# Moving the first tile's low part to VectorE and reordering VectorE's work between routing and experts

**Trace summary.** How to read it: one execution, slowest core, us unless ns; L and a number is a source line. 1 busy time by engine, 2 the same in 40 slices (tenths; PEclk the granted TensorE clock), 3 DMA queues, 4 the chain that set the end, 5 groups by cost and what they waited for, 6 DMA issues and landing times.

```text
span 898.4 us, 19131 instructions
## 1 busy us (share of the span) xinstructions
PE 874.8 (97%) x6829; PEld 788.9 (88%) x6830; DVE 555.3 (62%) x822; ACT 433.4 (48%) x794; POOL 300.5 (33%) x265
## 2 busy tenths in 40 slices
PE   7999999989999999999999999999999999999997
PEld 5788888868788888888888899999999999999997
DVE  4677777768902699950280045552568898878882
ACT  5455555552444343444334556665666744343330
POOL 5577776643643445643353210000000011111111
PEclk9999999999999999999999999999999999999999
DMA  5355555514812577643110038645467545343421
GB/s 156 109 167 151 154 154 156 137 44 148 277 68 70 173 243 254 217 131 103 47 60 33 24 84 209 168 128 137 126 183 208 162 135 175 119 141 118 136 76 48
DMA packets 127445, 122.01 MB, mean 136 GB/s; under 512 B 35808, under 2 KB 102496, under 8 KB 127392
## 3 DMA queue, kind: packets, MB, share of 16 engines
q1 hardware_dynamic: 119680, 103.09, 39.3%
q0 software_dynamic: 3504, 11.28, 4.0%
q10 hardware_dynamic: 4208, 6.93, 2.1%
HBM read 86.39 MB, written 34.88 MB: 135 GB/s over the span
## 4 chain that ended last, share of the span: by engine, by line
PE 89%; DVE 4%; SPq 3%; DMA 1%; issue 1%; ACT 0%; POOL 0%; POOLq 0%; DVEq 0%; ACTq 0%
PE bank L713 23%; PE bank L715 22%; PE bank L714 22%; PE bank L787 4%; PE bank L727 3%; PE bank L741 3%; PE bank L922 2%; PE bank L708 2%; PE bank L768 2%; PE bank L892 1%; PE bank L761 1%; DVE w_lo L1492 1%; PE bank L961 1%; SPq L359 1%; PE bank L750 1%
## 5 line engine op out<-in xcount | busy, mean ns | idle before, releaser
L696 POOL DMA_INDIRECT out<-temps,ids x18 | 25.1, 1396 | 326.5 <-DVE temps L1563 324.1
L713 PE MATMUL bank<-ops,place 128*128 128x384 f32 (+1 forms) x357 | 119.5, 335 | 1.9 <-DVE place L1662 1.7
L667 POOL TENSOR_TENSOR h_lo<-h_raw,h_hi 128x512 fp32r<-128x512 f32 x49 | 76.7, 1586 | 128.4 <-ACT h_hi L1174 128.4
L715 PE MATMUL bank<-ops,place 128*128 128x384 f32 (+1 forms) x357 | 118.3, 331 | 0.0
L714 PE MATMUL bank<-ops,place 128*128 128x384 f32 (+1 forms) x357 | 118.3, 331 | 0.0
L1625 DVE TENSOR_TENSOR temps<-temps,bank 128x384 f32<-128x384 f32 x72 | 39.7, 553 | 74.9 <-PE bank L715 74.6
L1531 DVE CAST w_hi<-ahead 128x1024 fp32r<-128x1024 f32 x48 | 54.4, 1134 | 47.3 <-PE bank L715 47.2
L713 PE MATMUL bank<-place,ops 128*128 128x256 f32 x294 | 83.2, 283 | 0.0
L714 PE MATMUL bank<-place,ops 128*128 128x256 f32 x294 | 83.2, 283 | 0.0
L715 PE MATMUL bank<-place,ops 128*128 128x256 f32 x294 | 83.2, 283 | 0.0
L713 PE MATMUL bank<-w_hi,h_hi 128*128 x200 | 80.4, 402 | 1.1 <-POOL h_lo L667 0.9
(11 more groups left out here) (239 smaller groups left out, 2161.3 us busy)
## 6 DMA issues: line engine op xcount, KB each, us to landing
ahead<-in_moe_w SPq DMA_DIRECT2D x56, 512.0 KB, 4.6
h_rows<-temps SPq DMA_DIRECT2D x96, 192.0 KB, 2.4
w_raw<-h_rows SPq DMA_DIRECT2D x17, 512.0 KB, 4.2
y_sorted<-y ACTq DMA_DIRECT2D x25, 256.5 KB, 3.0
raw<-h_rows SPq DMA_DIRECT2D x10, 512.0 KB, 3.6
tail<-h_rows SPq DMA_DIRECT2D x9, 512.0 KB, 3.7
qk<-in_k SPq DMA_DIRECT2D x32, 128.0 KB, 2.8
vs<-in_v SPq DMA_DIRECT2D x32, 128.0 KB, 2.3
```

Source lines behind the costliest of these rows:

```text
L667: nc.gpsimd.tensor_tensor(h_lo[:, fs, :], h_raw[:, fs, :], h_hi[:, fs, :].bitcast(F32), ALU.subtract).then_inc(h_lo_done, 1)
L696: nc.gpsimd.indirect_dma_start(out=out[:, :], out_offset=bass.IndirectOffsetOnAxis(ap=ids[:, t:t + 1], axis=0), in_=o_sb[2 * (s % 2) + i], ...
L713: mm(o, left_hi, right_hi, start=first, stop=False, skip_group_check=shared)
L715: return mm(o, left_lo, right_hi, start=False, stop=last, skip_group_check=shared)
```

**Timings so far.**

- time, median of 3: 902.79 us
- lowest, highest: 898.41 us, 903.02 us
- the profiled execution's own time, its span: 900.29 us, 898.4 us
- TensorE busy: 874.8 us, 97% of the span
- VectorE busy: 555.3 us, 62%
- ScalarE busy: 433.4 us, 48%
- GpSimd busy: 300.5 us, 33%
- chain that ended last: TensorE, VectorE, all others: 89%, 4%, 7%

**Task.**

```python
def _moe_ref(x, w_gate, w_output_gate, w1, w2):      # x: 2304 x 512, 8 experts, hidden 1024
    logits = x @ w_gate
    e_idx = np.argmax(logits, axis=1)
    probs = np.exp(logits - logits.max(-1, keepdims=True))
    probs /= probs.sum(-1, keepdims=True) + 1e-09
    gate_w = probs[np.arange(N), e_idx]
    eom = 1.0 / (1.0 + np.exp(-(x @ w_output_gate)))
    for e in range(E):
        mask = e_idx == e
        h = np.maximum(x[mask] @ w1[e], 0.0)
        ye = h @ w2[e]
        out[mask] = gate_w[mask, None] * eom[mask, e, None] * ye
    return out
```

**Change tried.** Four things are altered. ScalarE no longer makes the raw copy of tile 0. VectorE, in place of GpSimd, makes the low part of tile 0, from the bank itself, behind its first `low_of_second`; the transpose of tile 1, which writes the same bank, waits for it. Six small steps on the gates go from behind the reduction of the token order to ahead of the wait for it. The reduction of the gates (`gate_t`) goes from behind the last `low_of_second` to right behind the table `tab_o`.

```diff
@@ GpSimd
             gather(0)
             gather(1)
-            low_rows(0)
             low_rows(1)
@@ TensorE, tile_transpose
-                if not (isinstance(t, int) and t == 0):
+                if isinstance(t, int) and t == 1:
+                    pe.wait_ge(xt_lo_done, 1)
+                elif not (isinstance(t, int) and t == 0):
                     pe.wait_ge(xt_hi_done, t)
@@ ScalarE, rows
-                nc.scalar.copy(xt_raw[:], src)
+                if not (isinstance(t, int) and t == 0):
+                    nc.scalar.copy(xt_raw[:], src)
                 nc.scalar.copy(rows_of(t)[0][:], src).then_inc(xt_hi_done, 1)
@@ VectorE
+            dve.wait_ge(route_exp, 1)
+            step(red(expsum, probs[:], AX_X, ALU.add))
+            step(tsc(expsum, expsum, 1e-9, None, ALU.add))
+            step(nc.vector.reciprocal(gate, expsum))
+            dve.wait_ge(z_exp, 1)
+            step(tsc(ez, ez, 1.0, None, ALU.add))
+            step(nc.vector.reciprocal(eom, ez))
+
             dve.wait_ge(perm_done, 1)
@@
-            dve.wait_ge(route_exp, 1)
-            step(red(expsum, probs[:], AX_X, ALU.add))
-            step(tsc(expsum, expsum, 1e-9, None, ALU.add))
-            step(nc.vector.reciprocal(gate, expsum))
-            dve.wait_ge(z_exp, 1)
-            step(tsc(ez, ez, 1.0, None, ALU.add))
-            step(nc.vector.reciprocal(eom, ez))
             step(tsr(gate, gate, eom, ALU.mult))
@@
-            for c in range(HALF):
+            low_of_second(0)
+            dve.wait_ge(xt_hi_done, 1)
+            nc.vector.tensor_tensor(xt_lo[:], bank[:, ps_x, :].rearrange("p (c t) -> p c t", c=KD), xt_hi[:].bitcast(F32),
+                                    ALU.subtract).then_inc(xt_lo_done, 1)
+            for c in range(1, HALF):
                 low_of_second(c)
@@
             tsc(tab_o[:], first2, float(N), None, ALU.add)
+            dve.wait_ge(gate_done, 1)
+            red(gate_t[:], bank[:, ps_perm, BANK // 2:BANK // 2 + 3 * T_MAX].rearrange("p (a t) -> p t a", a=3),
+                AX_X, ALU.add).then_inc(gate_ready, 1)
@@
             for c in range(HALF, CH):
                 low_of_second(c)
-            dve.wait_ge(gate_done, 1)
-            red(gate_t[:], bank[:, ps_perm, BANK // 2:BANK // 2 + 3 * T_MAX].rearrange("p (a t) -> p t a", a=3),
-                AX_X, ALU.add).then_inc(gate_ready, 1)
```

**Outcome.** New time over old: 0.9969, so close to no change.

| | before | after |
|---|---|---|
| time, median of 20 | 901.61 us | 898.06 us |
| lowest, highest | 898.41, 905.67 us | 896.06, 900.60 us |
| profiled execution: time, span | 900.29, 898.4 us | 898.41, 896.6 us |
| TensorE busy | 97% | 98% |

The ratio of after to before is 0.9969, with a 95% interval of 0.9956 to 0.9981: faster by 0.31%, or 2.8 us, between 1.7 and 4.0 us. (The 902.79 us known before the change was the median of three executions; twenty give 901.61 us.)

What follows compares the result with a forecast made beforehand. TensorE, 97% busy, was taken to bound the kernel, leaving only its seam gaps: 0.93 + 0.1 - 0.05, about 1.0 us. With the median of before near its upper end, it named 901.3 us, range 898.0 to 903.4 us.

Steps and rivals of the forecast that it cites:

- The wait of the first down product: Second gap, tile 0: reducing the gates earlier lets ScalarE start near 221 us and ends TensorE's wait, giving 0.93 us.
- The start of the up product: First gap, tile 0: TensorE's gate sums until 214.03 us hold it, so it hardly moves; 0.1 us for a later semaphore.
- The moved gate steps: Six VectorE steps, about 1.35 us, just fit its 1.43 us wait for the token order; gather a few hundredths later.
- The slide of VectorE's weight work: VectorE's chunks 4 to 7 and later weight splits slide back some 0.5 us at most, behind TensorE's need of them.

**Why the prediction was right, and where it was too small.**

The change made the kernel 2.8 us faster (ratio 0.9969, interval 0.9956 to 0.9981). The main cause, as predicted, is that gaps of TensorE at the seam between routing and the experts closed: between the two traces the stretch from the up product to the down product of the first tile shrank by 1.27 us, and that from the gate sums to the up product by 0.34 us. The prediction named 1.0 us of gain; that was too little, because both terms were mis-sized and the granted clock was missing.

**The wait of the first down product: right, mis-sized.** The prediction put ScalarE's 4.30 us of waiting for the reduced gates on the path to the first down product and booked TensorE's wait of 0.93 us as the gain. Between the traces the stretch from the up product to the down product of tile 0 shrank from 14.48 to 13.21 us, by 1.27 us. A wait also keeps the matmul behind it from overlapping with the one ahead, so closing one gives back the wait and the overlap. With the gate reduction moved alone the kernel took 0.9977 of the time of before (0.9959 to 0.9995). That the wait of 0.93 us stood in the trace of before was in part luck: of five traces of kernels in which ScalarE waits for late gates before it takes up the hidden rows, two had a wait of 0.8 to 0.9 us for the low hidden rows, two had one of 0.3 to 0.9 us for the gather of tile 2 in its place, and the fifth, with that gather issued early, had neither. The stretch was 14.4 to 14.9 us in the first four, which ran tile 0 at 2.4 GHz, and 13.2 to 13.4 us in the five traces that have both the early gate reduction and the low part on VectorE and ran tile 0 at 2.4 GHz. In the trace of the gate reduction moved alone it was 15.4 us, apart from 1.5 us more that the matmuls of tile 0 took at 1.2 GHz, since TensorE then waited 1.4 us for the gather. So the times show that moving the gate reduction gained, and which wait it closed in most executions is not shown.

**The start of the up product: the limit misread, the term mis-sized.** The prediction said that TensorE's own gate sums, not the low part of tile 0, hold up the up product, and allowed 0.1 us. The low part, which ended at 213.78 us, was what ended last: the up product started 0.31 us behind it, and 0.31 to 0.34 us behind it in four other traces with GpSimd on the low part. With VectorE on it the sums do bind, and the distance from their start to the up product was 2.41 to 2.43 us in every trace in which the order of the sums was kept. With GpSimd it was 2.75 us in before and 2.42 to 3.08 us in the other five, as GpSimd took 1.29 to 1.99 us; so the term is worth 0.34 us between the two traces and from nothing to 0.67 us from one execution to the next. With the low part alone moved to VectorE the ratio was 0.9985 (0.9963 to 1.0007). The two parts alone, at 0.9977 and 0.9985, are not told apart.

**The moved gate steps: right.** The prediction counted six steps of 1.35 us together; the diff moves five, which took 1.32 us in before. They fit into VectorE's wait of 1.43 us and delay the first gather by 0.2 us, which the sum had as 0.05 us. Alone they gave 1.0003 (0.9979 to 1.0026), and the change without them 0.9967 (0.9950 to 0.9984): nothing is seen of a gain, and the prediction had said why, since TensorE reaches the gate sums only after the gather, whenever their table is ready.

**The slide of VectorE's weight work: right.** It cost nothing: TensorE waits for no weight split in tiles 0 and 1 of the trace of after. The slide may even have had a use, told below.

**The granted clock: missing.** The prediction counted waits and took the clock as given, which put this term at nothing. The mean clock of TensorE rose from 0.9937 (99 executions) to 0.9951 (32), and the mean span fell by 3.3 us. On one chip it was 0.9939 before and 0.9954 after, on another 0.9939 before and 0.9952 with the two parts without the steps. Among the executions of before, 0.001 of clock goes with 0.83 to 0.96 us of span (the slopes in three groups of them), so that difference is worth about 1.2 to 1.3 us, an estimate; the remaining 2.0 us, with a standard error of 0.25 us, are the closed gaps (1.27 + 0.34 us by the two traces) and 0.4 us in which the next point may have its share. That the clock follows idle time at this place is shown by taking 60 of 80 throwaway matmuls (their result is never read; they keep TensorE busy while it waits for the first gather) away from the kernel after: the mean clock fell to 0.9889 and the mean span rose by 5.2 us. That it was the closed gaps that raised the clock by 0.0014 fits this and is argued, not shown. The Trainium skill, in TensorE: Matmul & The Clock Gate, section "What's actually happening", has it that "the default state is throttled, and activity releases the throttle"; by that rule fewer gaps mean fewer slow stretches, and those clocks agree.

**The gather of tile 2: missing, not shown by the time.** Another wait, which the traces with both parts lack, does not stand in the trace of before either, and that trace was all that the prediction had. In four other traces with GpSimd on the low part of tile 0, TensorE waited 0.3 to 1.4 us, at 226 to 230 us, for the gathered rows of tile 2; in the traces with VectorE on it only the one with 20 throwaway matmuls had such a wait. GpSimd issued that gather in 0.96 us just ahead of VectorE's weight chunks 4 to 7 (219.44 and 219.82 us in after), and in 1.77 us where those chunks were already running. With the gather alone issued earlier in the kernel before, the wait was gone and the ratio 0.9991 (0.9977 to 1.0005), which leaves open whether anything was gained.

**What stays open.** What each part gives to the clock is not settled. The gate reduction moved alone had a mean clock of 0.9943 and the low part alone 0.9947, each with a standard error of 0.0005 or 0.0006, and these are not told apart from each other or from before. The traces hint at the low part: in three of five traces with 80 throwaway matmuls and GpSimd on the low part, TensorE waited 0.4 us for it and then ran the matmuls of tile 0 at 1.2 GHz (1.5 us lost); in the five with VectorE on it, 80 throwaway matmuls and the gate sums undivided, none did. Five traces on each side are a hint and no proof. Nor is it settled how often an execution of before waits for the low hidden rows and how often for the gather.

**The named time.** 901.3 us started from a median of three executions, 902.79 us; twenty gave 901.61 us. The measured 898.06 us lies in the range of 898.0 to 903.4 us by 0.06 us. Where the gain comes from was largely right; that the time still fell inside a range built around a third of that gain owes something to luck. With both terms at full size, the better start and 1.26 us for the clock (0.0014 at 0.9 us for each 0.001), which the prediction did not have, the sum would have been 901.61 - 1.27 - 0.34 - 1.26 = 898.7 us.

**A faster kernel.** With the gate sums divided around the first transpose, in the places where TensorE waits for the gather and for the low part, the ratio to before was 0.9956 (0.9938 to 0.9974) and the mean span 895.60 us against 896.27 us of after (and 896.29 us of the two parts without the steps on the same chip). The up product started 2.3 us after the first transpose (208.96 to 211.29 us) in place of 3.5 us. The means differ by 0.67 us with a standard error of 0.37 us, so it beats before beyond doubt and after only probably.

**What to carry to other kernels.**

A gap of the bounding engine is worth its waiting time plus the overlap that the wait prevented; read it as the distance between the two starts on both sides, not from the wait column. Where TensorE is short of work at a seam, look up where the stretches at 1.2 GHz fall in several executions: one on the dense matmuls cost 1.5 us here, and one on throwaway matmuls is not free either, since the work behind them started 0.86 us later. Look at several traces before you book a wait as the gain: of the four traces with late gates and tile 0 at 2.4 GHz two showed another wait in its place. Moving work into a wait pays only if the one who waits for that work is held up by nothing else.

**What the hardware showed that had not been expected.**

- Nothing that the result needs depends on the 60 throwaway matmuls that were taken out, and without them TensorE ran some 10 us at 1.2 GHz, reaching into tile 0; the kernel lost 5.2 us in the mean.
- Most of the spread between executions of the kernel before goes with the clock: spans from 895.8 to 899.4 us at a mean clock of 0.996 or more (24 of 99 executions), and 900.7 to 905.9 us at 0.991 or less (20 of 99).
- The low part of one tile, 128 x 512 numbers, took GpSimd 1.29 to 1.99 us in the traces at this place, and VectorE, reading the bank itself, 0.69 us each time.
- One VectorE step on 128 x 25 numbers, a TENSOR_TENSOR, took 0.19 us (217.19 us in the trace of the gate reduction alone) and 1.24 to 1.28 us in the five traces in which it began 0.05 to 0.09 us behind GpSimd's low part of tile 1; it ended within 0.05 us of that low part each time.
- GpSimd's issue of the gather of tile 2 took 0.96 us where it began ahead of VectorE's weight chunks 4 to 7, and 1.76 to 1.98 us where they were running. The Trainium skill, in GPSIMD Engine Reference, section "Specifications", has GpSimd's interfaces to SBUF shared with VectorE, with contention when VectorE's instruction has two inputs in SBUF; those chunks are such instructions, and these durations agree.
